# The first span of a Strassen-form down projection: two blocks trade places, loads and token sums reordered

**Trace summary.** How to read it: one execution, slowest core, us unless ns; L and a number is a source line. 1 busy time by engine, 2 the same in 40 slices (tenths; PEclk the granted TensorE clock), 3 DMA queues, 4 the chain that set the end, 5 groups by cost and what they waited for, 6 DMA issues and landing times.

```text
span 788.9 us, 15528 instructions
## 1 busy us (share of the span) xinstructions
PE 781.2 (99%) x6110; PEld 639.4 (81%) x6110; DVE 587.6 (74%) x934; ACT 471.2 (60%) x741; POOL 65.3 (8%) x156
## 2 busy tenths in 40 slices
PE   8999999999999999999999999999999999999998
PEld 5888888888887888888888888888878888888886
DVE  6988989987897897647663336656699698779775
ACT  4768887777864546456664456656744555445543
POOL 1223233322210000000000000000000000000000
PEclk9999999999999999999999999999999999999999
DMA  8845876775859498386755686545923730562002
GB/s 298 310 161 187 251 219 204 210 204 165 256 154 303 165 364 266 101 261 215 281 197 174 214 279 227 188 160 190 394 83 109 269 130 27 172 239 97 27 1 80
DMA packets 80663, 154.42 MB, mean 196 GB/s; under 512 B 6480, under 2 KB 31184, under 8 KB 80592
## 3 DMA queue, kind: packets, MB, share of 16 engines
q1 hardware_dynamic: 80592, 153.45, 58.3%
HBM read 96.80 MB, written 56.62 MB: 194 GB/s over the span
## 4 chain that ended last, share of the span: by engine, by line
PE 86%; DVE 5%; DMA 4%; ACT 2%; issue 2%; SPq 1%; POOL 1%; POOLq 0%; DVEq 0%; ACTq 0%
PE hid_a L823 22%; PE scores_ps L823 19%; PE hid_b L823 19%; PE attn_ps L823 12%; PE probs_ps L823 6%; PE attn_ps L816 3%; DMA g_scratch<-g_out 3%; PE scores_ps L788 3%; PE probs_ps L800 1%; DMA x_scratch<-x_stage 1%; DVE ring_lo L1346 1%; SPq L543 1%; ACT xw_raw L1068 1%; DVE g_blk L1561 0%; DVE lnT L1402 0%
## 5 line engine op out<-in xcount | busy, mean ns | idle before, releaser
L999 ACT ACTIVATE ring_hi<-g_blk 128x512 fp32r<-128x512 f32 x168 | 105.8, 632 | 107.8 <-PE hid_b L823 40.1
L1346 DVE TENSOR_TENSOR ring_lo<-g_blk,ring_hi 128x512 fp32r<-128x512 f32 x168 | 115.7, 689 | 38.0 <-ACT ring_hi L999 34.8
L1207 ACT ACTIVATE g_out<-g_out 128x512 f32<-128x512 f32 x72 | 45.4, 630 | 68.7 <-DVE g_out L1545 36.8
L823 PE MATMUL scores_ps<-x_op_P_hi,w_hi 128*128 128x512 f32 x144 | 56.1, 390 | 0.0
L823 PE MATMUL scores_ps<-x_op_P_lo,w_hi 128*128 128x512 f32 x144 | 56.0, 389 | 0.0
L823 PE MATMUL scores_ps<-x_op_P_hi,w_lo 128*128 128x512 f32 x144 | 56.0, 389 | 0.0
L823 PE MATMUL hid_b<-ring_hi,w_hi 128*128 128x512 f32 x128 | 50.0, 391 | 0.2 <-DVE ring_lo L1346 0.2
L823 PE MATMUL hid_b<-ring_lo,w_hi 128*128 128x512 f32 x128 | 49.8, 389 | 0.0
L823 PE MATMUL hid_b<-ring_hi,w_lo 128*128 128x512 f32 x128 | 49.8, 389 | 0.0
L999 ACT ACTIVATE wide_hi<-ln_blk 128x1024 fp32r<-128x1024 f32 x32 | 33.6, 1060 | 24.0 <-DVE ln_blk L1476 8.3
L1346 DVE TENSOR_TENSOR wide_lo<-ln_blk,wide_hi 128x1024 fp32r<-128x1024 f32 x32 | 38.8, 1220 | 8.3 <-ACT wide_hi L999 8.1
(11 more groups left out here) (230 smaller groups left out, 2075.8 us busy)
## 6 DMA issues: line engine op xcount, KB each, us to landing
g_scratch<-g_out SPq DMA_DIRECT2D x96, 256.0 KB, 2.8
g_blk<-g_scratch SPq DMA_DIRECT2D x48, 512.0 KB, 7.2
attn_buf<-qk_in SPq DMA_DIRECT2D x32, 440.0 KB, 5.9
attn_buf<-v_in SPq DMA_DIRECT2D x32, 384.0 KB, 3.8
ln_scratch<-lnT SPq DMA_DIRECT2D x24, 512.0 KB, 6.3
ln_blk<-ln_scratch SPq DMA_DIRECT2D x24, 512.0 KB, 6.7
w_raw<-w_in SPq DMA_DIRECT2D x16, 512.0 KB, 4.4
t_raw<-x_scratch SPq DMA_DIRECT2D x24, 256.0 KB, 4.1
```

The source lines that it names most:

```text
L823: mm = pe.matmul(psum, weights[i], data[j], start=first and n == 0, stop=last and n == 2, skip_group_check=goes_on)
L999: return act.activation(dst, src, ACT.Copy)
L1207: act.activation(x, x, ACT.Prelu, alpha=0.01).then_inc(s_g[q], 1)
L1346: return ve.tensor_tensor(dst, x, hi.bitcast(f32), ALU.subtract)
```

**Starting point.**

| | before |
|---|---|
| median of 3 runs | 792.14 us (790.58 to 792.35) |
| profiled execution, its own time | 790.68 us |
| profiled execution, span | 788.9 us |
| TensorE busy (PE) | 781.2 us, 99% |
| VectorE busy (DVE) | 587.6 us, 74% |
| ScalarE busy (ACT) | 471.2 us, 60% |
| TensorE busy, 580 to 590 us | 9.76 of 10.00 us |
| VectorE busy, 580 to 590 us | 10.00 of 10.00 us |
| VectorE busy, 560 to 570 us | 5.13 of 10.00 us |
| share of the DMA engines, 560 to 570 us | 1.03 |

**Computes.**

```python
n_tokens, d_model, d_ff = (3072, 512, 2048)

def _moe2_ref(x, w_in, w_out) -> np.ndarray:
    h = x @ w_in
    g = np.maximum(0.01 * h, h)
    return (g @ w_out).astype(np.float32)
```

**Change tried.** In the first span only, the products take the order P1, P2, P6, P3, P7, P5, P4 that the later spans have (P3 was split around P6). Blocks 21 and 22 trade their places in the on-chip memory. The loads at the border go 11, 22, the first two chunks of 12, then 21, then the rest of 12, with the store of block 12's slice before the last ahead of block 21's loads. The sums t3 begin at P1's fifth step, t2 at P2's first, and so on, one for each step; the two sums of c11 move to the fifth and sixth step of P3.

```diff
--- before.py
+++ after.py
@@ -135,9 +135,6 @@
     def slices(p, first=0, last=PAIRS2):
         return [(b, p, j) for j in range(first, last)]
 
-    if b == 0:
-        return (slices("P1") + slices("P2") + slices("P3", 0, 4) + slices("P6") + slices("P3", 4) + slices("P7") +
-                slices("P5") + slices("P4"))
     return [step for p in ("P1", "P2", "P6", "P3", "P7", "P5", "P4") for step in slices(p)]
 
 
@@ -412,7 +409,7 @@
         range(112 + 8 * k, 120 + 8 * k, 2) if b == 0 else (120, 122, 76, 78))] for k in range(2)] for b in range(2)]
     g_out = [{q: at(f"g_out{s}_{q}", x * KB, [P, HALF]) for q, x in zip((11, 22, 21, 12), places)}
              for s, places in enumerate(((193, 195, 197, 199), (14, 190, 205, 46)))]
-    g_blk = {q: at(f"g_blk{q}", x * KB, [P, PAIRS2, HALF]) for q, x in ((11, 80), (21, 96), (12, 112), (22, 16))}
+    g_blk = {q: at(f"g_blk{q}", x * KB, [P, PAIRS2, HALF]) for q, x in ((11, 80), (22, 96), (12, 112), (21, 16))}
     ring = [[at(f"ring{s}_{x}", (k + 2 * i) * KB, [P, HALF], f32r) for i, x in enumerate(("hi", "lo"))]
             for s, k in enumerate((76, 201, 128, 193))]
     part1 = [at(f"part1_{f}", x * KB, [P, HALF]) for f, x in enumerate((197, 199))]
@@ -671,8 +668,8 @@
                     sp.wait_ge(s_first_lo, PAIRS2)
                     sp.wait_ge(s_rest_lo, PAIRS2)
                 elif b == 0:
-                    sp.wait_ge(s_up, UP_COUNT[UPS - 1, {11: ("P1", "P2"), 21: ("P6", "P5"), 12: ("P7", "P7"),
-                                                        22: ("P4", "P3")}[q][c // 2]])
+                    sp.wait_ge(s_up, UP_COUNT[UPS - 1, {11: ("P1", "P2"), 22: ("P6", "P5"), 12: ("P7", "P7"),
+                                                        21: ("P4", "P3")}[q][c // 2]])
                 else:
                     sp.wait_ge(s_ring_lo, down_count(b - 1, {11: "P5", 12: "P7", 21: "P4", 22: "P3"}[q], j + 1))
                     if q == 22:
@@ -727,10 +724,10 @@
                     load_op(b + 1, 6)
                 if i == UPS - 1:
                     for c in range(4):
-                        load_g(0, 21, c)
-                    load_g(0, 12, 0)
-                else:
-                    store_g(i - 1, 12)
+                        load_g(0, 22, c)
+                    for c in range(2):
+                        load_g(0, 12, c)
+                store_g(i - 1, 12)
                 if i in (3, 11):
                     load_t(b + 1, 1)
                 elif i in (5, 13):
@@ -740,12 +737,8 @@
                     load_op(b + 1, 3)
                 elif 15 <= i < UPS - 1:
                     load_w2(i - 7)
-            load_g(0, 22, 0)
-            load_g(0, 12, 1)
-            load_g(0, 22, 1)
-            store_g(UPS - 2, 12)
-            for c in (2, 3):
-                load_g(0, 22, c)
+            for c in range(4):
+                load_g(0, 21, c)
             for c in (2, 3):
                 load_g(0, 12, c)
             for q in (22, 21, 12):
@@ -1323,7 +1316,7 @@
                 for f in range(2):
                     if p == "P2" and j == 3:
                         part_of_p1(b, f)
-                    elif p == "P3" and j == (3 if b else 6):
+                    elif p == "P3" and j == 3:
                         part_of_u2(b, f)
                     elif p == "P5" and j == 3:
                         part_of_u3(b, f)
@@ -1656,17 +1649,18 @@
                 if DOWN_AT[b, p, j] >= RING:
                     ring_low(b, p, j)
                 if b == 0:
-                    if p == "P2" and j >= 4:
+                    if p == "P1" and j >= 4:
                         t3(b, j - 4)
-                    elif p == "P3" and j < 4:
-                        t3(b, j + 4)
+                    elif p == "P2" and j < 4:
                         t2(b, j)
+                    elif p == "P2":
+                        t3(b, j)
                     elif p == "P6" and j < 4:
                         t2(b, j + 4)
                     elif p == "P6":
                         t4(b, j - 4)
-                    elif p == "P3":
-                        t4(b, j)
+                    elif p == "P3" and j < 4:
+                        t4(b, j + 4)
                 elif p == "P1":
                     t3(b, j)
                 elif p == "P2":
@@ -1675,7 +1669,9 @@
                     t4(b, j)
                 if p == "P7":
                     t1(b, j)
-                if p == "P6" and j == 3:
+                if b == 0 and p == "P3" and j in (4, 5):
+                    c11(b, j - 4)
+                elif b >= 1 and p == "P6" and j == 3:
                     c11(b, 0)
                     c11(b, 1)
                 if p == "P4":
```

**Effect.** Change in run time: +0.36%.

The changed kernel takes 793.91 us (median of 10 executions, 791.68 to 795.98), the kernel before 790.58 us in the same series (10 executions, 789.58 to 792.35). The ratio is 1.0036, with a 95% interval of 1.0025 to 1.0047: slower, by 2.8 us as the ratio has it (2.0 to 3.7 us), and the two medians lie 3.3 us apart. The profiled execution took 794.50 us, its span is 792.7 us.

The account below looks back on a forecast made before the run. The prediction took TensorE to bound the kernel where the change acts, in Down. It summed 792.14 us + 3.3 us wait - 0.4 us regained = 795.0 us, and predicted 794.9 us, range 793.2 to 796.3 us.

Parts of the forecast that it names:

- The main cause, a sum asked of VectorE before its data had landed: At P1's sixth step: t3 of slice 0 needs block 12's first chunk, landing at 564.9 us; TensorE waits 3.3 us.
- The 0.4 us to be had near P6: At 588.73 to 589.36 us TensorE loses 0.40 us to a crowded VectorE; evening out the sums returns about 0.4 us.
- Block 21 "just early enough": At P2, itself shifted to 570.4 us: block 21, issued later, should land near 568.1 us, just in time.
- The clock: Behind the wait at P1's sixth step: the prediction's sum named no loss from a lower TensorE clock.
- The strongest way to the other side: At P1's sixth step: block 12's first chunk lands by about 561 us, no wait, 791.7 us; no separate chance given.

**Why the prediction was right.**

The prediction was 794.9 us: 792.14 us, plus 3.3 us for one wait, less 0.4 us regained elsewhere, so a step of 2.8 to 2.9 us. Measured were 793.91 us beside 790.58 us. That is a ratio of 1.0036 and a step of 2.8 us (2.0 to 3.7 us), or 3.3 us between the medians. The level is 1 us lower than predicted because the ten executions of the kernel before have a median 1.6 us below that of the first three. The step is the predicted one, but its terms are not quite those that were named.

The main cause of the slowdown is one wait. TensorE stood still for 2.8 us (2.9 us lost from start to start) at the sixth step of product P1, for a lower half of its operand that stood in VectorE's program behind a sum whose block had not yet landed.

**The main cause, a sum asked of VectorE before its data had landed: right.** The sum is t3 of slice 0 (block 22 less block 12), and it needs the first chunk of block 12. The prediction had that chunk land at 564.9 us and TensorE wait 3.3 us. VectorE waited for it until 564.35 us (4.13 us idle), and TensorE lost 2.9 us, in a place where it had lost nothing before. With the products back in the old order the wait stayed (2.7 us, ratio 1.0042). With the early sums alone put into the kernel before, the first of them waited 5.5 us for its data and TensorE 4.3 us, and the kernel took 797.52 against 791.06 us. With block 12's first chunk moved two places ahead in the queue the wait fell from 2.8 to 0.6 us, the sums untouched. With all loads interleaved by the time of their need the loss was gone (ratio 1.0002).

**The 0.4 us to be had near P6: right by the trace, and small.** The prediction put a gap of 0.63 us between two starts near 589 us down to a crowded VectorE. The gap is absent in the changed kernel's trace, and also in that of the kernel before with nothing changed but c11's two sums spread over two steps. In that kernel's time it can't be proved (ratio 0.9992, 0.9983 to 1.0002). Nor is it sure that in the changed kernel the spreading removed it: with the new loads alone, the sums as crowded as before and TensorE 2 us late, it was gone too, all but 0.07 us.

**Block 21 "just early enough": right for the changed kernel, and a hidden cost.** The prediction took block 21 to land at 568.1 us, in time for a P2 that the first wait had put off; it was there at 567.49 us, and P2 started at 571.56 us. Without the first wait the block is late: the kernel before with the new places and loads alone waits 1.9 us at P2's first step and takes 1.6 us more by its ratio of 1.0020. Hence no repair of one wait brings the whole back. Sums three steps later took 793.40 against 791.06 us, and block 12 two chunks earlier 792.55 against 791.33 us.

**The clock: missing from the sum.** After the wait the changed kernel's profile shows eight matmuls 0.43 us apart instead of 0.227 us, at a granted clock of 0.60 over 566 to 570 us: half speed, 1.2 instead of 2.4 GHz, for most of that stretch. It cost 1.6 us. The Trainium skill, "TensorE: Matmul & The Clock Gate", section "HAM oscillation — how this bites in real kernels", describes this: a wait for data throttles the clock, and the next work starts cold. The trace agrees in part, for a second profile of the same kernel waited 2.0 us and kept its clock.

The ten executions split by the clock. The five with a mean clock of 0.999 or more have a median of 792.98 us, 2.4 us above the kernel before, which would fit a wait of 2.9 us less the 0.5 us regained. The five with less have a median of 794.76 us, 4.2 us above. In a second series of eight the two groups of four were 0.8 and 3.4 us above (791.99 and 794.55 against 791.15 us). So the loss by the wait differs too, and the one profile of that series shows the shorter wait of 2.0 us.

The prediction's wait was 0.4 us too long, and its clock term was zero where an estimate gives about 0.8 us on average (1.6 us in half of the executions). The two errors partly cancel, and the number owes some of its closeness to that. With twelve unused matmuls laid into the wait the matmuls that followed kept 0.23 us, though the median moved by only 0.8 us (792.96 against 793.75 us), within the intervals.

**The strongest way to the other side** (the queue drains otherwise, the chunk lands by 561 us, and the wait vanishes) did not happen: the chunk landed at 564.3 us. In the changed kernel's trace the load took about as long as in the kernel before, since as many bytes stood ahead of it. The Trainium skill, "DMA: Bandwidth & Descriptors", section "Queues, rings and completion order", says that each engine takes up descriptors in the order of its ring; the traces agree, in that the time to landing went from 10.8 to 8.6 us when two chunks of 512 KB stood behind the load instead of ahead of it.

**What to carry to other kernels.**

When an operation moves earlier in an in-order engine's program, look up when its data lands, not when its turn comes: an early place costs nothing only if the data is older than the place, and everything behind it in that program waits too. In a backed-up queue the bytes ahead set the landing time, here 1.1 us for each 512 KB (2.2 us for two chunks) up to 1.3 us (an estimate from the 410 GB/s of the trace). So loads should stand in the order of their first use, chunk by chunk, rather than block by block. Then look behind the first wait for a second that it hides. Here the version of the changed kernel with its loads interleaved by first use and t3 two steps later, from P1's seventh step on, had neither. With a ratio to the kernel before of 0.9988 (0.9980 to 0.9997) it was faster than both kernels.

**What the hardware showed that was not expected.**

An idle TensorE can cost more than its wait. After waits of 2.7, 2.8 and 4.3 us the profiles show starts 0.43 us apart for 3 to 5 us; after waits of 1.3 to 2.0 us they show none. Those are seven profiles, and the changed kernel's own executions split evenly (nine of eighteen), so this gives no length of wait that is safe.

The mean clocks of all executions point the same way. With the wait of 4.3 us all six had one under 0.999. With a wait of 2.0 to 2.8 us (the changed kernel, and the same with the old order of the products) it was 13 of 24. With the smaller waits (sums three steps later, new loads alone, block 12 two chunks earlier) it was four of 31. With no idle TensorE there (the filled wait, c11 spread, interleaved loads with later sums) it was none of 35. The mean clock is no proof of this one wait, though: two of twelve were under 0.999 with the loads interleaved and the sums left early, where the profile shows no wait over 0.2 us, and so were eight of the 72 executions of the kernel before that were timed beside the experiments.

The times of the changed kernel also spread more: its ten executions span 4.3 us, against 2.1 us in twelve for the version without waits and 1.6 us in eleven with the wait filled.
